# The last chunk's inner layer: sixteen blocks of w_in in pairs, each pair by seven block products

## What was changed

In the last chunk the inner layer is computed for pairs of inner blocks. The 256 x 512 slice of w_in for a pair and the 512 x 768 slice of x are each taken as 2 x 2 blocks, and seven products of sums of blocks stand for the eight block products. A pair takes 7 x 6 = 42 matmuls of 384 columns, and there are 8 pairs. The seven blocks of x (three as they are, four sums) are made and split once; each pair's weights come unsplit from DRAM, GpSimd makes their four sums, ScalarE the high parts and VectorE the low parts, in three buffer sets. For each pair ScalarE copies three products out of PSUM, GpSimd adds them up in two sums, and VectorE makes three more sums before the tanh. The order of the chunk becomes pairs 0, 1, 2, outer group 0, pairs 3, 4, outer group 1, pairs 5, 6, outer group 2, pair 7, outer group 3, with the second layer's first seven products before the last two units of outer group 3. The split weights of the second layer (`w2_in_hi`) and its input's parts (`y_hi`, `y_lo`) now lie where the seven blocks of x lay, and so are written once pair 7's products are done. The places in SBUF and the DMA loads move along and are left out here.

```diff
-EARLY = 29
...
+LAST = [("P", 0), ("P", 1), ("P", 2), ("B", 0), ("P", 3), ("P", 4), ("B", 1), ("P", 5), ("P", 6), ("B", 2), ("P", 7), ("B", 3)]
+PRODUCTS3 = [(S2, T2, 2), (A11, B11, 0), (S1, T1, 1), (S3, T3, 2), (A12, B21, 0), (S4, B22, 1), (A22, T4, 2)]
+L6, L1, L5, L7, L2, L3, L4 = range(7)
+SETS3 = ((0, 1, 2), (3, 4, 5))
+WSET = (0, 1, 2, 1, 0, 1, 0, 1)
+Y3 = [(g, m, half) for g in range(3) for m in range(KC) for half in (1, 0)] + [
+    (3, 0, 1), (3, 1, 1), (3, 2, 1), (3, 0, 0), (3, 1, 0), (3, 2, 0), (3, 3, 1), (3, 3, 0)]
+Y3_AT = {u: n for n, u in enumerate(Y3)}
+Y3_BANKS = (6, 7, 3, 4) * 6 + (6, 7, 0, 1, 2, 3, 6, 7)
+OPEN3 = 5
+BEFORE_PAIR0 = 6
...
+W2_ORDER = [T2, B11, T1, T3, B21, B22, T4]
...
+        w2_in_hi = [xs[:, b, 0:HK * 512].rearrange("p (k n) -> p k n", k=HK) for b in range(NB)]
+        y_hi = xs[:, :, HK * 512:HK * 640].rearrange("p a (k n) -> p a k n", k=HK)
+        y_lo = xs[:, :, HK * 640:HK * 768].rearrange("p a (k n) -> p a k n", k=HK)
+        y_raw = xs_raw[:, :, HK * 640:HK * 768].rearrange("p a (k n) -> p a k n", k=HK)
...
+            def sum_w3(p):
+                s = WSET[p]
+                a11, a12, a21, a22, s1, s2, s3, s4 = [w3_raw[s][:, n] for n in range(8)]
+                pool.wait_ge(w3_in[s], set_loads(p))
+                pool.tensor_tensor(s1, a21, a22, ALU.add).then_inc(w3_sum, 1)
+                pool.tensor_tensor(s3, a11, a21, ALU.subtract).then_inc(w3_sum, 1)
+                pool.wait_ge(w3_sum, 4 * p + 1)
+                pool.tensor_tensor(s2, s1, a11, ALU.subtract).then_inc(w3_sum, 1)
+                pool.wait_ge(w3_sum, 4 * p + 3)
+                pool.tensor_tensor(s4, a12, s2, ALU.subtract).then_inc(w3_sum, 1)
+            def sum3(p, other):
+                pool.wait_ge(l_kept, 3 * p + 3)
+                pool.tensor_tensor(kept3[:, other], kept3[:, other], kept3[:, L1], ALU.add).then_inc(l_sum, 1)
+            def xs_low(n, b):
+                pool.wait_ge(xs_hi_done, (B11, T1, T2, B21, T3, B22, T4).index(b) + 1)
+                first, half = {B11: (0, 0), B21: (HK, 0), B22: (HK, 1)}[b]
+                pool.tensor_tensor(xs_lo[b], x3_part(first, half), xs_hi[b].bitcast(F32), ALU.subtract).then_inc(xsb_split, 1)
+            sum_w3(0)
+            for n, b in enumerate((B11, B21, B22)):
+                xs_low(n, b)
+            sum_w3(1)
+            late = None
+            for kind, n in LAST:
+                if late is not None:
+                    g_low(h3_index(late, 2))
+                if kind == "P":
+                    sum3(n, L5)
+                    sum3(n, L6)
+                if late is not None:
+                    g_low(h3_index(late, 3))
+                    late = None
+                if kind == "P":
+                    if n == 0:
+                        sum_w3(2)
+                    g_low(h3_index(n, 0))
+                    g_low(h3_index(n, 1))
+                    late = n
+                elif n == 0:
+                    sum_w3(3)
+                    sum_w3(4)
+                elif n == 1:
+                    sum_w3(5)
                     sum_w2i()
+                    sum_w3(6)
                     pool.memset(st[:], -0.5).then_inc(powc_done, 1)
-                if j == 12:
+                elif n == 2:
+                    sum_w3(7)
+                else:
                     sum_y(0)
                     y_low(0)
...
+                    p, q = divmod(n - H3, 4)
+                    if q == 0:
+                        act.wait_ge(l_done, 7 * p + L2 + 1)
+                    else:
+                        act.wait_ge(l_added, 3 * p + q)
+                    act.activation(th[:, n % 2, 0:CHL], h3_source(*divmod(n - H3, 4)), ACT.Tanh, scale=0.5).then_inc(th_done, 1)
...
+            def xs_high(b):
+                if b < T1:
+                    first, half = {B11: (0, 0), B21: (HK, 0), B22: (HK, 1)}[b]
+                    act.wait_ge(x_done, len(PARTS) * NP)
+                    act.activation(xs_hi[b], x3_part(first, half), ACT.Copy).then_inc(xs_hi_done, 1)
+                else:
+                    act.wait_ge(xs_sum_done, b - T1 + 1)
+                    act.activation(xs_hi[b], xs_sum[b], ACT.Copy).then_inc(xs_hi_done, 1)
+            def w3_high(p):
+                s = WSET[p]
+                act.wait_ge(w3_in[s], set_loads(p))
+                act.activation(w3_hi[s][:, A11:A12 + 1], w3_raw[s][:, 0:2], ACT.Copy).then_inc(w3_hi_done, 1)
+                act.wait_ge(w3_sum, 4 * p + 4)
+                act.activation(w3_hi[s][:, A22:S4 + 1], w3_raw[s][:, 3:8], ACT.Copy).then_inc(w3_hi_done, 1)
+            def keep3(p, product):
+                act.wait_ge(l_done, 7 * p + product + 1)
+                if p:
+                    act.wait_ge(l_added, 3 * p - (product == L6))
+                act.activation(kept3[:, product], bank[SETS3[p % 2][PRODUCTS3[product][2]]][:, 0:CHL], ACT.Copy).then_inc(l_kept, 1)
...
+            for b in (B11, T1, T2, B21, T3, B22, T4):
+                xs_high(b)
+            w3_high(0)
+            w3_high(1)
...
-                if b == T4:
-                    act.wait_ge(h_done, HALL)
-                act.activation(w2_in_hi[b], w2_in_raw[:, b], ACT.Copy).then_inc(w2i_hi, 1)
+                act.wait_ge(l_done, 7 * (NPAIR3 - 1) + W2_ORDER.index(b) + 1)
+                act.activation(w2_in_hi[b], w2_in_raw[b][:], ACT.Copy).then_inc(w2i_hi, 1)
...
+            late = None
+            for kind, n in LAST:
+                if late is not None:
+                    g_high(h3_index(late, 2))
+                if kind == "P":
+                    keep3(n, L6)
+                    keep3(n, L1)
+                if late is not None:
+                    g_high(h3_index(late, 3))
+                    late = None
+                if kind == "P":
+                    keep3(n, L5)
+                    if n == NPAIR3 - 1:
+                        w2i_high(W2_ORDER[0])
+                    tanh(h3_index(n, 0))
+                    tanh(h3_index(n, 1))
+                    g_high(h3_index(n, 0))
+                    tanh(h3_index(n, 2))
+                    g_high(h3_index(n, 1))
+                    tanh(h3_index(n, 3))
+                    if n == 0:
+                        w3_high(2)
+                    late = n
+                elif n == 0:
+                    for i in range(2 * KC):
+                        first_y3(i)
+                        if i == 1:
+                            w3_high(3)
+                        if i == 4:
+                            w3_high(4)
+                elif n == 1:
+                    w3_high(5)
+                    w3_high(6)
+                elif n == 2:
+                    w3_high(7)
+                else:
+                    for b in W2_ORDER[1:]:
+                        w2i_high(b)
+                    for what in range(3):
+                        y_high(0, what)
...
+            def xs_add():
+                dve.wait_ge(x_done, len(PARTS) * NP)
+                dve.tensor_tensor(xs_sum[T1], x3_part(0, 1), x3_part(0, 0), ALU.subtract).then_inc(xs_sum_done, 1)
+                dve.wait_ge(xs_sum_done, 1)
+                dve.tensor_tensor(xs_sum[T2], x3_part(HK, 1), xs_sum[T1], ALU.subtract).then_inc(xs_sum_done, 1)
+                dve.tensor_tensor(xs_sum[T3], x3_part(HK, 1), x3_part(0, 1), ALU.subtract).then_inc(xs_sum_done, 1)
+                dve.wait_ge(xs_sum_done, 2)
+                dve.tensor_tensor(xs_sum[T4], x3_part(HK, 0), xs_sum[T2], ALU.subtract).then_inc(xs_sum_done, 1)
+            def xs_low(b):
+                dve.wait_ge(xs_hi_done, (B11, T1, T2, B21, T3, B22, T4).index(b) + 1)
+                dve.wait_ge(xs_sum_done, 4)
+                dve.tensor_tensor(xs_lo[b], xs_sum[b], xs_hi[b].bitcast(F32), ALU.subtract).then_inc(xst_split, 1)
+            def w3_low(p):
+                s = WSET[p]
+                dve.wait_ge(w3_sum, 4 * p + 4)
+                dve.wait_ge(w3_hi_done, 2 * p + 1)
+                dve.tensor_tensor(w3_lo[s][:, 0:2], w3_raw[s][:, 0:2], w3_hi[s][:, A11:A12 + 1].bitcast(F32), ALU.subtract)\
+                    .then_inc(w3_split, 1)
+                dve.wait_ge(w3_hi_done, 2 * p + 2)
+                dve.tensor_tensor(w3_lo[s][:, 3:8], w3_raw[s][:, 3:8], w3_hi[s][:, A22:S4 + 1].bitcast(F32), ALU.subtract)\
+                    .then_inc(w3_split, 1)
+            def add3(p, q):
+                a, b, c = [bank[x][:, 0:CHL] for x in SETS3[p % 2]]
+                if q == 1:
+                    dve.wait_ge(l_done, 7 * p + L7 + 1)
+                    dve.wait_ge(l_sum, 2 * p + 1)
+                    dve.tensor_tensor(kept3[:, 4], c, kept3[:, L5], ALU.add).then_inc(l_added, 1)
+                elif q == 2:
+                    dve.wait_ge(l_done, 7 * p + L3 + 1)
+                    dve.wait_ge(l_sum, 2 * p + 2)
+                    dve.tensor_tensor(b, b, kept3[:, L6], ALU.add).then_inc(l_added, 1)
+                else:
+                    dve.wait_ge(l_done, 7 * p + L4 + 1)
```

(199 more changed lines are left out.)

207 lines of the change are left out of this document (80 added, 127 removed).

## The computation

```python
attn_out = _attn_ref(**attn_kwargs)
x = np.ascontiguousarray(attn_out.transpose(0, 2, 1, 3)).reshape(B * S, H * D)
# first layer (_moe_ref): n_tokens, d_model, d_ff = (2304, 512, 2048)
h = x @ w_in
g = h * (1.0 / (1.0 + np.exp(-h)))
x = (g @ w_out).astype(np.float32)
# second layer (_moe2_ref): n_tokens, d_model, d_ff = (2304, 512, 1024)
h = x @ w_in
h_max = np.max(h, axis=-1, keepdims=True)
e = np.exp(h - h_max)
sm = e / (np.sum(e, axis=-1, keepdims=True) + 1e-09)
solu = h * sm
mu = np.mean(solu, axis=-1, keepdims=True)
var = np.mean((solu - mu) ** 2, axis=-1, keepdims=True)
ln = (solu - mu) / np.sqrt(var + 1e-06) * g_ln
return (ln @ w_out).astype(np.float32)
```

## The kernel as it stood

| | before |
|---|---|
| median time | 829.86 us |
| profiled execution: its own time | 829.34 us |
| profiled execution: span in the trace | 827.6 us |
| PE busy | 798.1 us (96%) |
| VectorE (DVE) busy | 539.4 us (65%) |
| ScalarE (ACT) busy | 441.8 us (53%) |
| GpSimd (POOL) busy | 440.9 us (53%) |
| chain that ended last: PE, DVE | 86%, 9% |

### Profiler output for the unedited kernel

The page is one execution under the profiler, slowest core; times in us unless marked ns, Lnnn a source line. Parts: engine busy times, 40 slices in busy tenths (PEclk is TensorE's granted clock), DMA queues, the critical chain, the costliest instruction groups (busy, mean ns, idle before and its releaser), DMA issues.

```text
span 827.6 us, 12894 instructions
## 1 busy us (share of the span) xinstructions
PE 798.1 (96%) x4466; PEld 680.8 (82%) x4466; DVE 539.4 (65%) x1016; ACT 441.8 (53%) x962; POOL 440.9 (53%) x455
## 2 busy tenths in 40 slices
PE   5878899999999999999999999999999999999997
PEld 3667688888888888878888889999999888888886
DVE  6899685786965857777675342154439777767663
ACT  5898676675755645656545234325135444444431
POOL 6899377757754645456454313164534555555510
PEclk8898999999999999999999999999999999999999
DMA  5622258667675455364443458333300000000001
GB/s 160 177 81 70 100 173 282 200 217 237 199 252 191 131 185 174 118 198 145 165 143 128 153 171 312 128 127 127 126 5 0 26 26 27 27 13 26 26 21 43
DMA packets 68431, 105.71 MB, mean 128 GB/s; under 512 B 29072, under 2 KB 40336, under 8 KB 68240
## 3 DMA queue, kind: packets, MB, share of 16 engines
q1 hardware_dynamic: 68064, 104.85, 38.7%
q10 hardware_dynamic: 304, 0.05, 0.0%
HBM read 83.38 MB, written 21.50 MB: 127 GB/s over the span
## 4 chain that ended last, share of the span: by engine, by line
PE 86%; DVE 9%; issue 2%; ACT 1%; SPq 1%; DMA 1%; POOL 0%; POOLq 0%; DVEq 0%
PE banks L1578 23%; PE banks L1590 23%; PE banks L1733 10%; PE banks L1660 10%; PE banks L1554 6%; PE banks L1527 5%; PE banks L1478 4%; DVE pt_lo L1214 2%; PE banks L1720 2%; PE banks L1484 1%; DVE neg_max L1196 1%; PE banks L1544 1%; DVE k_lo L1158 1%; DMA q_raw<-in_q_t 1%; DVE phi L1163 1%
## 5 line engine op out<-in xcount | busy, mean ns | idle before, releaser
L1590 PE MATMUL banks<-g_hi,wr 128*128 128x512 f32 (+1 forms) x640 | 196.1, 375 | 0.5 <-POOL g_lo L758 0.4
L1590 PEld LDWEIGHTS banks<-g_hi,wr 128*128 128x128 f32 x640 | 118.4, 188 | 15.5 <-POOL g_lo L758 0.8
L1578 PE MATMUL banks<-xc_hi,wr 128*128 128x512 f32 x384 | 130.6, 401 | 0.0
L740 POOL TENSOR_SCALAR prob<-prob,inv_sum,gate_all 128x576 f32<-128x576 f32 (+2 forms) x144 | 106.2, 748 | 42.6 <-DVE inv_sum L1207 42.5
L758 POOL TENSOR_TENSOR g_lo<-gu,g_hi 128x512 fp32r<-128x512 f32 x48 | 63.7, 1326 | 116.8 <-ACT g_hi L937 116.7
L1590 PE MATMUL banks<-g_lo,wr 128*128 128x512 f32 (+1 forms) x320 | 117.5, 367 | 0.0
L895 ACT ACTIVATE pt_hi<-banks 128x512 fp32r<-128x512 f32 x144 | 71.7, 519 | 49.3 <-PE banks L1527 47.7
L1214 DVE TENSOR_TENSOR pt_lo<-banks,pt_hi 128x512 fp32r<-128x512 f32 x144 | 81.6, 586 | 6.7 <-ACT pt_hi L895 5.6
L888 ACT ACTIVATE prob<-banks,neg_max 128x576 f32<-128x576 f32 (+2 forms) x144 | 78.1, 549 | 13.2 <-DVE neg_max L1196 9.5
L1578 PEld LDWEIGHTS banks<-xc_hi,wr 128*128 128x128 f32 x384 | 72.2, 188 | 14.3
L1578 PE MATMUL banks<-xc_lo,wr 128*128 128x512 f32 x192 | 74.8, 390 | 0.0
(11 more groups left out here) (146 smaller groups left out, 1885.2 us busy)
## 6 DMA issues: line engine op xcount, KB each, us to landing
wr<-split_w SPq DMA_DIRECT2D x96, 512.0 KB, 3.4
split_w<-wr SPq DMA_DIRECT2D x32, 512.0 KB, 4.5
k_raw<-in_k_t SPq DMA_DIRECT2D x16, 288.0 KB, 3.3
out<-o SPq DMA_DIRECT2D x18, 256.0 KB, 2.0
q_raw<-in_q_t SPq DMA_DIRECT2D x16, 256.0 KB, 2.8
vm_raw<-in_v_main SPq DMA_DIRECT2D x16, 256.0 KB, 3.3
wr_raw<-in_w_in SPq DMA_DIRECT2D x16, 256.0 KB, 4.1
wr_raw<-in_w_out SPq DMA_DIRECT2D x16, 256.0 KB, 4.2
```

What stands on the lines that cost most here:

```text
L740: pool.tensor_scalar(pr, pr, inv_sum[i % 2][:, columns(t, h)], gate, ALU.mult, ALU.mult).then_inc(prob_done, 1)
L1578: mm = pe.matmul(out_bank, w[:, a, k], x[:, k], start=(i == 0), stop=(i == 3 * KC - 1))
L1590: mm = pe.matmul(out_bank, w[:, a, k], g, start=(i == 0), stop=(i == 11))
```

## Forecast, written ahead of the run

PE was taken as the limit in the last chunk. The terms -8.2 + 4 + 2 + 0.5 + 2.7 summed to +1.0 us, read as no change: 830.5 us, range 824 to 837 us.

## Timing with the edit

Run time went up by 3.7%.

The change makes the kernel slower: 860.45 us (median of 4) against 829.53 us before, a ratio of 1.037 with a 95% interval of 1.0349 to 1.0392. The forecast was 830.5 us, no change, with a range of 824 to 837 us. One of the four runs of the kernel before took 2000 us, the other three 828.2 to 829.9; without it the median before is 829.19 us.

The account below looks back on a forecast made before the run.

Parts of the forecast that it names:

- the gain: Last chunk, on PE: 384 - 336 = 48 fewer matmuls of 384 columns at 0.171 us, 8.2 us off the path setting the end.
- the start: Before pair 0: VectorE's sums and low parts of x and pair 0's weights start PE at about 493, not 489.2: 4 us.
- price of 1.4 ns per element: VectorE at the start: four sums and four low parts of x take about 8 us, pair 0's weights 2.4 us.
- pair 1: Its fourth product waits while ScalarE splits pair 2's weights before pair 1's copies: 2 us; a few tenths in later adjoining pairs.
- the second layer's first products: After pair 7: splitting the second layer's weights lasts about 15 us, PE has 12.3 us of work to cover it: 2.7 us.
- The case named for a slower end: All eight pairs: copies, sums and adds hold PE up another 2 us each, about 847 us; slower by over 2% 0.03.

## Afterwards

### Why the prediction was wrong

**The main cause.** PE stands idle for 24.0 us at four places, each time until VectorE has done something, and runs at a low clock for a while after each, which costs 6.8 us more; the prediction's sum had no term for the clock. With the side work moved to other places in the queues, or from GpSimd to VectorE, nothing left out and the same matmuls, the kernel took 840.58 us instead of 860.45; without the seven low parts of the second layer's first matrix as well, 834.34 us, 4.7 us above the 829.61 us of the kernel before that was measured beside it. So of the 31 us 20 come from where the side work stands and 6 from those seven low parts, and not from the seven products on PE.

**Right: the gain.** 48 matmuls fewer at 0.171 us were to give 8.2 us (the whole sum, 1.0 us more than 829.86, is 830.9 us; the forecast wrote 830.5, which changes nothing here). Between 526 and 574 us PE did 276 matmuls in 47.6 us without a wait, 0.1725 us each; the gain is there.

**Right in kind, too small: the start.** The prediction had PE begin 4 us later, because VectorE must first make the sums and low parts of x and pair 0's low parts; it waited 7.6 us, and 1.8 us more went at a low clock. The work was listed rightly. What failed is its price of 1.4 ns per element: it is a mean over seven low parts in the kernel before, of which five took 1.22 us and only the two that began while a GpSimd operation ran took more, 1.47 and 2.33 us. Here GpSimd was at work from 486.7 us on. Four operations that take 0.95 us each alone took 5.70, and pair 0's two took 5.4 us (2.29 + 3.08), where 2.4 had been expected and those of pair 1 took 2.2 later (0.69 + 1.49). With three low parts of x taken away from GpSimd and given to VectorE, pair 0's two took 3.1 us and the wait fell to 4.71 us, although VectorE had more to do in all.

**Right in size: pair 1.** Expected were 2 us because ScalarE splits pair 2's weights before pair 1's copies, and some tenths; pair 1 waited 1.2 and 0.8 us. Pair 0 waited 1.1 us, which the prediction did not have: ScalarE's copies stood behind its high parts for pair 1, and those waited for GpSimd's sums, which stood behind three low parts of x. With these low parts on VectorE that wait was gone.

**Right in kind, a little small: the second layer's first products.** The prediction put 2.7 us there because the seven low parts can only be made behind pair 7. The wait was 3.9 us, and 1.4 us more went at a low clock. Without those low parts the wait was gone. Two waits that follow, of 0.6 and 1.6 us for the parts of y of the second pair of tiles, were not in the sum either and stayed in every run.

**Missed: the second layer's sums in GpSimd's queue (6.9 us and 2.2 us at a low clock).** The prediction went through the queues of VectorE and ScalarE and did not follow GpSimd's through outer group 1. There the 11 us of sums for the second layer stood before the sums for pair 6; VectorE waited for those, and did not do the adds of two outer units behind them, the first of which frees the PSUM bank that pair 5's second product needs. With the sums moved behind those for pair 7 this wait went, but the kernel took 856.13 us, because VectorE's work there grew beside them; in gaps in which VectorE had no such work they cost nothing that the trace shows.

**Missed: what follows the second layer's first products (5.6 us and 1.4 us at a low clock).** The prediction ended its sum at those products. Before the change six outer units followed them and covered the first softmax; now two do. The softmax and 8.1 us of low parts of the second matrix stand between them and the first product with that matrix. With these low parts made earlier, while PE did the seven products, the wait was gone and the kernel took 853.66 us.

**The case named for a slower end.** It was that the chain of copies, sums and adds holds PE up by another 2 us in each of the eight pairs, 847 us in all. The time went that way, but not for that reason: from pair 2 on no product waited for a copy or a sum, and pairs 0 and 1 lost 3.1 us in all.

### What to carry to other kernels

When an algorithm saves matmuls by making sums, follow every in-order queue, GpSimd's too, to the end of the stretch: ask at each wait which later work stands behind it, and whom that work releases (a bank, a buffer), since the one that pays need not use the data that is late. When work moves into another's memory and so to a later time, look also at what used to cover the stage behind it. And a side engine's price from rows in which its neighbour was mostly idle is a lower bound: where both will run, take it from rows in which both run.

### What the runs showed of the hardware

VectorE and GpSimd hold each other up. A VectorE subtraction of 512 elements from SBUF with both inputs there took 0.69 us alone and 2.86 us beside a GpSimd sum of 1,024 elements; two scalings took 0.87 and 4.20 us; GpSimd's own sums of 256 elements went from 0.74 to 1.72 us. A VectorE add with one input in PSUM did not change (two in 1.01 and 1.11 us). By the Trainium skill, SBUF — State Buffer, section "Who interferes with whom", a VectorE instruction with two SBUF inputs contends with a GpSimd instruction that reads SBUF, one that has only one SBUF input outside certain fast modes does not, and the second to come waits for the whole of the first. These rows agree: 2.86 is close to 0.69 plus the 2.40 us of the GpSimd sum that began just before it, and the adds were untouched. The scalings have one tensor in SBUF as input and were slowed all the same; whether they ran in one of those modes no row here shows.

PE's granted clock fell to its lower level in the long waits and stayed there for a while after them. In the wait of 7.6 us the rows show 0.50 from 495 to 497 us already, while PE stood idle, and 0.50 for 3.7 us after it, that is 1.2 instead of 2.4 GHz; after the wait of 6.9 us they show 0.51 for 5.0 us. Behind the wait of 3.9 us the mean of the window was 0.57. The waits of 1.1 and 1.2 us in pairs 0 and 1 had no such stretch behind them: the matmuls went on 0.17 us apart. The length of the wait alone does not decide it: with the low parts of x moved to VectorE a wait of 1.79 us had a stretch at 0.50 behind it (505 to 507 us), and without the seven low parts of the second layer's first matrix a wait of 1.79 us at the same product had none (1.00 from 503 us on).
